# Reordering the opening of a fused attention and two-MLP kernel, with idle wide products on TensorE

**Profile.** How to read it: one execution, slowest core, us unless ns; L and a number is a source line. 1 busy time by engine, 2 the same in 40 slices (tenths; PEclk the granted TensorE clock), 3 DMA queues, 4 the chain that set the end, 5 groups by cost and what they waited for, 6 DMA issues and landing times.

```text
span 510.4 us, 9836 instructions
## 1 busy us (share of the span) xinstructions
PE 480.4 (94%) x3113; PEld 460.5 (90%) x3113; DVE 324.3 (64%) x647; ACT 213.1 (42%) x508; POOL 235.0 (46%) x250
## 2 busy tenths in 40 slices
PE   4796989999999999999999999999999999998996
PEld 3675988998999999998999899999899999997996
DVE  7756697848788465539778456446779632236653
ACT  1441445345634423145645323234664522235552
POOL 3540548553747326133856324332665622225673
PEclk9957899999999999999999999999999999999999
DMA  6866332022445490002444291002243320004563
GB/s 109 180 123 133 122 102 88 9 81 79 116 92 125 93 149 3 0 1 58 116 113 90 96 146 37 0 0 47 89 111 91 89 66 2 0 1 113 134 126 96
DMA packets 80725, 41.14 MB, mean 81 GB/s; under 512 B 51548, under 2 KB 80684, under 8 KB 80684
## 3 DMA queue, kind: packets, MB, share of 16 engines
q1 hardware_dynamic: 80684, 40.65, 35.9%
HBM read 38.67 MB, written 1.97 MB: 80 GB/s over the span
## 4 chain that ended last, share of the span: by engine, by line
PE 65%; issue 16%; DVE 9%; POOL 5%; ACT 2%; ACTq 0%; POOLq 0%; DVEq 0%
PE bank L956 32%; PE bank L964 15%; PE bank L967 7%; PE bank L922 2%; POOL hidT L834 1%; PE bank L910 1%; POOL decay_rhs L801 1%; POOL w L826 1%; PE bank L886 1%; PE bank L917 1%; PE bank L928 1%; PE bank L900 1%; PE bank L941 1%; DVE u L739 1%; PE bank L901 1%
## 5 line engine op out<-in xcount | busy, mean ns | idle before, releaser
L834 POOL TENSOR_TENSOR hidT<-hid,hidT 128x384 fp32r<-128x384 f32 x112 | 119.0, 1062 | 233.4 <-ACT hidT L494 232.9
L494 ACT CAST hidT<-hid 128x384 fp32r<-128x384 f32 x112 | 57.5, 513 | 134.7 <-DVE hid L722 93.7
L956 PE MATMUL bank<-x2T,win 128*128 128x384 f32 x512 | 100.2, 339 | 1.4 <-ACT x2T L535 0.8
L956 PEld LDWEIGHTS bank<-x2T,win 128*128 128x128 f32 x512 | 87.6, 188 | 3.2 <-issue 1.7
L716 DVE SCALAR_TENSOR_TENSOR u<-th,bank 128x384 f32<-128x384 f32 x48 | 26.6, 554 | 89.4 <-ACT th L516 85.4
L956 PE MATMUL bank<-xT,wg 128*128 128x384 f32 x384 | 77.0, 343 | 4.9 <-DVE u L716 4.1
L956 PE MATMUL bank<-xT,wv 128*128 128x384 f32 x384 | 76.9, 343 | 0.0
L956 PEld LDWEIGHTS bank<-xT,wg 128*128 128x128 f32 x384 | 67.3, 192 | 6.4 <-issue 3.3
L964 PE MATMUL bank<-w,hidT 128*128 128x320 f32 x384 | 68.3, 313 | 3.6 <-POOL w L826 3.0
L956 PEld LDWEIGHTS bank<-xT,wv 128*128 128x128 f32 x384 | 67.7, 191 | 1.1 <-DVE hid L722 0.3
L739 DVE TENSOR_SCALAR u<-bank,alpha_sb 128x384 f32<-128x384 f32 x64 | 39.4, 616 | 40.3 <-PE bank L956 39.5
(11 more groups left out here) (127 smaller groups left out, 626.5 us busy)
## 6 DMA issues: line engine op xcount, KB each, us to landing
shared<-in_moe_w_out SPq DMA_DIRECT2D x38, 320.0 KB, 5.2
shared<-in_moe_w_in SPq DMA_DIRECT2D x34, 256.0 KB
shared<-in_moe_w_in SPq DMA_DIRECT2D x34, 128.0 KB
q_in<-in_q SPq DMA_DIRECT2D x12, 160.0 KB, 4.3
k_in<-in_k SPq DMA_DIRECT2D x12, 160.0 KB, 4.6
v_in<-in_v SPq DMA_DIRECT2D x12, 160.0 KB, 4.4
o_in<-in_o_gate SPq DMA_DIRECT2D x12, 160.0 KB, 4.5
shared<-in_moe_w_gate SPq DMA_DIRECT2D x6, 256.0 KB
```

The source lines that it names most:

```text
L494: a.copy(hidT[:, i % NH, 0], hid[:, i % 2]).then_inc(s_hid_hi, 1)
L834: gp.tensor_tensor(hidT[:, i % NH, 1], hid[:, i % 2], hidT[:, i % NH, 0].bitcast(F32), ALU.subtract).then_inc(s_hid_lo, 1)
L956: last = te.matmul(dst, w[:, blk, col:col + P], x[:, part, xb, :], start=(n == 0), stop=(n == len(terms) - 1))
```

**Timings so far.**

- median of 3 runs: 516.35 us (515.98 to 519.56)
- profiled execution, its own time: 512.15 us
- its span, first to last instruction: 510.4 us
- mean granted TensorE clock: 0.978
- first `gate` product starts: 48.35 us
- busy: TensorE, VectorE, ScalarE, GpSimd: 480.4, 324.3, 213.1, 235.0 us

**Task.**

```
m_new = max(f_gate[t] + m, i_gate[t])
f_stab, i_stab = exp(f_gate[t] + m - m_new), exp(i_gate[t] - m_new)
C = f_stab * C + i_stab * outer(v[t], k[t]);   n = f_stab * n + i_stab * k[t]
y[t] = sigmoid(o_gate[t]) * (C @ q[t]) / max(|n . q[t]|, 1)
...
x  = y as (1536, 320)
xn = x / sqrt(mean(x * x) + 1e-6) * rms_g
x2 = (silu(xn @ w_gate) * (xn @ w_val)) @ w_out        # inner width 1536
h  = x2 @ w_in                                         # inner width 2048
out = (max(h, 0) + alpha * min(h, 0)) @ w_out2
```

**Modification.** Four edits; the first three move items, the fourth adds products. What is computed stays as it was.

1. In the list of the attention, `scale` of group g-1 moves from ahead of `D1` of group g to behind `S` of group g. This list is used in the opening and also for the attention that runs beside the MLPs.
2. In the opening alone, the transposes `xT` of groups 0 and 1 move from the end to right behind `intra` of the next group. They write the accumulator banks ACC[g], which nothing else uses yet, in place of A[1], A[2] and A[0].
3. The first five weight pieces are split behind other items: `inter` 0, `scale` 0, `inter` 1, `scale` 1, `inter` 2, where before they stood behind `S` 0, `intra` 0, `S` 1, `intra` 1, `S` 2.
4. In the opening, TensorE runs further 512-column products of constants into GV[1] ahead of most items, ahead of the item's waits: 48 in all, of which 12 stand ahead of `xT` of the last group and 5 ahead of the first `gate`.

```
-    ATT += [("qT", _g), ("kT", _g)] + [("norm", _g - 1)] * (_g > 0) + [("D0", _g)]
-    ATT += [("scale", _g - 1)] * (_g > 0) + [("D1", _g), ("S", _g), ("state", _g), ("inter", _g), ("intra", _g)] + [("norm", _g)] * (_g == G - 1)
+    ATT += [("qT", _g), ("kT", _g)] + [("norm", _g - 1)] * (_g > 0) + [("D0", _g), ("D1", _g), ("S", _g)]
+    ATT += [("scale", _g - 1)] * (_g > 0) + [("state", _g), ("inter", _g), ("intra", _g)] + [("norm", _g)] * (_g == G - 1)
 ATT += [("scale", G - 1)] + [("xT", g) for g in range(G)]
...
-PIECE_BEHIND = [11, 14, 21, 24, 31]
+PIECE_BEHIND = [("inter", 0), ("scale", 0), ("inter", 1), ("scale", 1), ("inter", 2)]
+
+OPENING = [a for a in ATT if a[0] != "xT"] + [("xT", G - 1)]
+for _g in range(G - 1):
+    OPENING.insert(OPENING.index(("intra", _g + 1)) + 1, ("xT", _g))
+
+KEEP = {("kT", 0): 4, ("xT", G - 1): 12}
+for _g in range(G):
+    KEEP.update({("D1", _g): 2, ("S", _g): 1, ("state", _g): 1, ("inter", _g): 1, ("intra", _g): 2})
+    if _g:
+        KEEP.update({("qT", _g): 2, ("kT", _g): 1})
+KEEP_GATE = 5
...
-for _n, _a in enumerate(ATT):
+for _a in OPENING:
     PROLOGUE.append(("att", _a))
-    PROLOGUE += [("weights", (k,)) for k, at in enumerate(PIECE_BEHIND) if at == _n]
+    PROLOGUE += [("weights", (k,)) for k, at in enumerate(PIECE_BEHIND) if at == _a]
...
+        def xbank(g, t):
+
+            return ACC[g] if opening(t) else A[(1, 2, 0)[g]]
...
+            def keep(count):
+
+                for _ in range(count):
+                    te.matmul(quad(GV[1]), identR[:, :], mid(maskR[:, :], P, 4, CH), start=True, stop=True)
+
             def att(what, g, t):
                 n = G * t + g
+                if opening(t):
+                    keep(KEEP.get((what, g), 0))
...
                     if j == 0:
+                        if opening(t):
+                            keep(KEEP_GATE)
                         pe.wait_ge(s_alpha, 1)
```

More of the change, by code:

```diff
@@ L201, in program, with opening @@
         X2BANK = [GV[0], GV[1], ACC[0]]
+        def opening(t):
+            return isinstance(t, int) and t == 0
+        def xbank(g, t):
+            return ACC[g] if opening(t) else A[(1, 2, 0)[g]]
         def wide(ap, *shape):
@@ L486, in att @@
                     act.wait_ge(s_x_mm, BACK + n + 1)
-                    a.copy(xT[:, 0, :, g * CH:(g + 1) * CH], tri(A[(1, 2, 0)[g]])).then_inc(s_x_hi, 1)
+                    a.copy(xT[:, 0, :, g * CH:(g + 1) * CH], tri(xbank(g, t))).then_inc(s_x_hi, 1)
             def round_hidden(t, i):
@@ L702, in att @@
                     dve.wait_ge(s_x_hi, n + 1)
-                    vec.tensor_tensor(xT[:, 1, :, g * CH:(g + 1) * CH], tri(A[(1, 2, 0)[g]]), xT[:, 0, :, g * CH:(g + 1) * CH].bitcast(F32), ALU.subtract).then_inc(s_x_lo, 1)
+                    vec.tensor_tensor(xT[:, 1, :, g * CH:(g + 1) * CH], tri(xbank(g, t)), xT[:, 0, :, g * CH:(g + 1) * CH].bitcast(F32), ALU.subtract).then_inc(s_x_lo, 1)
             def split_win(t, j):
@@ L933, in att @@
                     pe.wait_ge(s_val_mm, BACK + J1 * t)
-                    if g == 0:
+                    if opening(t):
+                        pass
+                    elif g == 0:
                         pe.wait_ge(s_tmp, G * t + G)
@@ L940, in att @@
                     for c in range(XB):
-                        last = te.transpose(A[(1, 2, 0)[g]][:, c * CH:(c + 1) * CH], xn[:, g, c * P:(c + 1) * P], ident[:, :])
+                        last = te.transpose(xbank(g, t)[:, c * CH:(c + 1) * CH], xn[:, g, c * P:(c + 1) * P], ident[:, :])
                     last.then_inc(s_x_mm, 1)
```

**Forecast.** The prediction took TensorE to bound the kernel in the steady part, so opening savings shift everything behind. Terms -1.9 - 2.8 = -4.7 us, taken from the timed 516.35 us, gave 511.65 us; range 509.3 to 515.5.

**Outcome.** New time over old: 0.9879, so faster.

The changed kernel took 508.77 us (median of 4 executions, 507.67 to 509.07) against 517.92 us for the kernel before (4 executions, 515.98 to 519.56). The ratio on record is 0.9879, with a 95% interval from 0.9834 to 0.9923: faster by 1.2%. It leaves out executions more than 1.5% above the fastest of their kernel, and so it is not the ratio of the two medians, 0.982. In later sessions the kernel before had a median of 515.2 to 515.8 us, so the gain is some 6 to 7 us and not the 9 us between the medians above.

What follows compares the result with a forecast made beforehand.

Steps and rivals of the forecast that it cites:

- the sum: Opening and first MLP steps: -1.9 us at the start of the first gate and -2.8 us behind it, together -4.7 us.
- Exponentials ahead of `scale`: Opening, groups 1 and 2: nothing won up to `pT` 1, then -1.9 us at `hsum` 1 and -2.4 us at `hsum` 2.
- Early transposes and the tail: End of the opening: subtraction +0.6 us, last transposes at full clock -0.4, product overshoot +0.3; first gate at 46.5 us.
- The clock at the first MLP steps: Behind the last hole: TensorE's 5.95 us at half clock run at full clock instead, -2.8 us.
- the first rival: Hole ahead of the last transposes: about 2.5 us idle remain and the clock falls again; 514.45 us, chance 0.17.
- Absorbed between 50 and 68 us: Rival, first MLP steps: full VectorE and a late `w_val` piece absorb gain; result -2.0, 514.35 us, chance 0.13.
- Reordering beside the MLPs: Later tiles: `D0`, `D1`, `S` of groups 1 and 2 follow each other directly; taken as 0, bound 3.1 us.
- The carried gap: Whole kernel: the timed median lay 4.2 us above the profiled execution, and this was carried over to the forecast.
- more than the sum: Rival, opening: in timed runs half clock lasts to the end of `intra` 2; 2.6 us more gain, 509.05 us, chance 0.09.

Runs made afterwards that it cites:

- tail-only: The changed kernel with only the 12 added products ahead of the last transposes and the 5 ahead of the first gate: median 511.22 us, ratio 0.9939.

**Why the prediction was right, and where it missed.**

Against the 516.35 us that the forecast starts from, the ratio makes 510.1 us: in the range of 509.3 to 515.5, 1.5 us under the forecast of 511.65. The median itself, 508.77 us, lies 0.5 us below the range. Faster by over 1% had a chance of 0.3 only, and with an interval from 0.8 to 1.7% that case is the likelier one. The step that missed is the last line of the sum: "The median of the timed runs lay 4.2 us above that execution and I carry that over."

- **Exponentials ahead of `scale`.** `pT` of group 1 at 25.66 us (forecast 25.7): nothing won up to there. Right, and the run without products shows the same 2.0 us that the products cost there. `hsum` 1 at 31.64 (31.2), `pT` 2 at 35.29 (34.8), `hsum` 2 at 40.23 (40.0). The 0.4 us too few at `hsum` 1 are contention, not at `xn`, where I looked for it (0.54 and 0.63 us), but at the two steps of `C`, 0.92 us beside GpSimd's remainder of piece 1 and 0.83 us beside its `kw` of group 2; in group 2, with neither beside them, they took 0.49 and 0.50 us. The rule of the Trainium skill (SBUF — State Buffer, "Who interferes with whom") covers those as well, and I had applied it to one instruction only.
- **Early transposes and the tail.** First gate at 46.29 us against 46.5, -2.06 against -1.9. The late transposes cost nothing, as argued.
- **The clock at the first MLP steps.** `out1` starts 5.61 us behind the first gate, at 51.90 us; in the kernel before it started 8.41 us behind it, at 56.76. That is another 2.8 us, as forecast; by the run without tail products 2.2 us in the median. The remaining hole was 1.57 us, not 2.5, and the clock held: the first rival did not come about. It was a near one: behind 2.61 us in the tail-only trace the clock did fall.
- **Absorbed between 50 and 68 us.** No: the wait for `u` moved by 5.0 us. ScalarE did wait for the piece of `w_val`, by 0.5 us, and it cost TensorE nothing.
- **Reordering beside the MLPs.** Taken at 0, measured at 0 within the noise.
- **The carried gap.** It was no constant of the measurement. It is 13.5 us more at half clock in most executions of the kernel before, worth 4.3 us, which the profiled execution happened to be without. Together with the moved items the products ahead of the tail take it away; with the old order they did not. The rival "more than the sum" had the mechanism, at a chance of 0.09, but in group 2; the trace of the tail-only kernel puts it into group 0. The kernel before itself was never traced in that group, so for it the place is inferred and not shown: from that trace, from the kernel without warm-up, and from the near match of 13.5 and 13.65 us.
- **Not foreseen:** the wait at the loop's boundary on TensorE itself, and the low clock behind it, 0.6 and 1.7 us. The profiled execution gained 3.3 us where the sum has 4.7.
- **Luck.** The two misses pull opposite ways: 1.4 us too much in the sum, 4.3 us too much in what was carried over. Without the first the time would lie further below the forecast.

Open are what the hole at the loop's boundary is, what decides between the groups of the kernel before, and where the clock fell in the kernel with products alone.

**What to carry to other kernels.**

When a profiled execution is faster than the median of the timed ones, the gap is part of the question: compare the mean granted clock of every execution before adding it as a constant. Idle products on TensorE paid here where it waits; on a dense stretch each cost its full 0.2 us, worth it only where it keeps the clock through small products. Here it helped to place them at the waits first and to add single ones until the spread of times closed. An exponential moved ahead of its neighbour gave next to nothing alone, because the next engine was late and the clock fell all the same; added products alone gave nothing either, and in 12 of 13 executions the mean clock was lower than in the traced one. Undo the edits in pairs as well as one at a time before calling one of them worthless.

**What the runs showed of the hardware.**

Dense work did not by itself bring the clock back: in the tail-only kernel it stayed at the lower level for 13.65 us while TensorE was busy 13.65 us, mostly with transposes and small products. A wait's length did not decide whether it fell: it held behind 2.70 us at the loop's boundary in one trace and fell among small products behind 0.56 us in another. And the same program gave groups of times some 4.3 us apart from one execution to the next, which a single profile cannot show. Two steps of VectorE with both inputs in SBUF took 0.92 and 0.83 us beside GpSimd, and 0.49 and 0.50 us without it.
